# Windowed attention, two routed experts and a SiLU feed-forward: attention in single precision, and x rows kept whole for the gate and the experts

## The chip, the cores and the metric

One core of one Trainium2 chip. The metric is the time on the device in microseconds (us); of several runs the median is taken.

## The reference, cut to what matters

Shapes: 2 batches, 8 heads, 768 positions, 64 per head; 1536 tokens of 512; 8 experts of 512x1024x512; a feed-forward of 512x2048x512. All inputs and the output are float32.

```python
scores = q @ k.T / sqrt(64)
keep = (pos_k < 4) | ((0 <= pos_q - pos_k) & (pos_q - pos_k < 128))
a = softmax(where(keep, scores, -1e9))
x = (a @ v) with heads side by side           # 1536 x 512
noisy = x @ w_gate + log1p(exp(x @ w_noise)) * noise
top2, weights = the two best of 8 experts, softmax over the two
x = sum over the two of weight * (relu(x @ w1[e]) @ w2[e])
h = x @ w_in
out = (h * sigmoid(h)) @ w_out
```

## The kernel before

Products on TensorE (PE) are made of half-precision numbers: each operand is scaled by a power of two and split into a high and a low half, and three products (high by high, high by low, low by high) are added up. What bears on the change:

- **Attention.** Two heads make a pair (8 pairs), two tiles of 128 queries of both heads a group (3 groups in a pair, 24 in all). Per pair `measure_qk` (DVE, L1150 to L1156) takes the largest of q, k and v, POOL reduces it over the partitions, `scale_qk` makes the powers of two. PE turns q and k (`turn`, L620), ACT and DVE write the two halves (`copy_turned` L906, `split_turned` L1177), v is split by `split_v` (L939, L1206). Per group PE makes the scores (`score`: a NEG row by one single-precision product, L646, and three products for each, L625 to L627); ACT copies the own tile to `comb` (L912), DVE lays the tile before over it where the mask says so and takes the maximum (`merge`, L1138, L1145); ACT makes four exponentials (L922) and the high half of the probabilities (L928); POOL the low half (`probs_low`, L515); PE turns both halves (`turn_probs`, L665, L670); DVE masks them (`mask_turned`, L1183 to L1185); PE multiplies by v (`attend`: sink keys L682, tiles L690 and L692); DVE divides (`normalise`, L1192 to L1197).
- The pairs run in a loop whose body is written out by hand, two pairs a turn; each engine goes through its own list in order and waits on semaphores. The lists interleave group g of a pair with group 2 of the pair before and with the turns for the next pair.
- **Gate pass.** When all x is there, a loop over 12 token tiles splits x (ACT L983, DVE L1321), stores both halves to DRAM (SP L421), turns eight half tiles (PE L727), copies them (DVE L1314) and makes the gate logits by 12 products (L735 to L737). Then DVE sorts out the routing (L1333 to L1420), and POOL gathers rows of x by token for the first slots (L541).
- **Experts.** 128 sorted rows make a slot. PE, for slot s: `up` (96 products, L775 to L777), turns of the rows of slot s + 2 (L727), `down` of slot s - 1 (24 products, L788 to L790). ACT copies the turned rows (`copy_xT`, L1019), which lets `up` of slot s + 2 go. ACT and DVE write the hidden halves (L1014, L1427). At the first slot of an expert the next expert's w1 is measured (L1215) and split (ACT L946, DVE L1244), at its last slot the next w2. The w2 of the first expert is measured and split after the routing.
- **Feed-forward.** 12 tiles, two halves of 1024. Per tile DVE adds up two gathered rows (`combine`, L1497, L1499), ACT and DVE split the sum (L1055, L1502), PE turns eight half tiles, DVE copies them (L1507, L1509).

Of the kernel before, what the change touches and what calls it, by code (L numbers as in the profile page):

```python
# [26 lines left out]
ds = bass.ds  # L27

P = 128
NEG = -2.0 ** 127  # L30
TINY_QK = 2.0 ** -30
TINY = 1e-30
EXPONENT = 0x7F800000
CONSTS = 39
# [16 lines left out]
def build(nc, q, k, v, w_gate, w_noise, noise, w1, w2, w_in, w_out, out):  # L51
# [12 lines left out]
    W = P + SINKS  # L64
    DC, FC = DM // P, F // P
# [5 lines left out]
    xs = nc.dram_tensor("x_split", [TOK, 2 * DM], F16, kind="Internal").ap()  # L71
# [3 lines left out]
    with ctx:  # L75
# [11 lines left out]
        identh = sb("identh", [P, P], F16)  # L87
        ones = sb("ones", [P, P], F32)
        onesh = sb("onesh", [P, P], F16)
        trih = sb("trih", [P, P], F16)  # L90
        neg_row = sb("neg_row", [P, P], F32)
        prev_mask = sb("prev_mask", [P, 4, P], I8)
        own_t = sb("own_t", [P, P], F16)
        prev_t = sb("prev_t", [P, P], F16)
        sink_add = sb("sink_add", [P, 2, NI, SINKS], F32)
        counts_i = sb("counts_i", [P, 2 * P], I32)
# [5 lines left out]


        x2T = sb("x2T", [P, 2 * DC, TOK], F16)
        arena = x2T[:].rearrange("p c t -> p (c t)").bitcast(F32)
        NQ = NI * P
        used = [0]

        def carve(n):
            used[0] += n  # L110
            assert used[0] <= DC * TOK
            return arena[:, used[0] - n:used[0]]

        q_sb = [carve(NQ).rearrange("p (i t d) -> p i t d", i=NI, t=2) for _ in range(2)]
        k_sb = [carve(NQ).rearrange("p (i t d) -> p i t d", i=NI, t=2) for _ in range(2)]
        qT, kT = (carve(S).bitcast(F16).rearrange("p (n s) -> p n s", n=2) for _ in range(2))
        probs = [carve(4 * W).rearrange("p (h w) -> p h w", h=4) for _ in range(2)]
        v_sb = [sb(f"v_sb{n}", [P, NI, 2, D], F32) for n in range(2)]
        v_sink = [sb(f"v_sink{n}", [4 * SINKS, 4, D + 1], F32) for n in range(2)]
        comb = sb("comb", [P, 2, NI, W], F32)  # L120

        qk_abs = [sb(f"qk_abs{n}", [P, 3], F32) for n in range(2)]
        qk_all = [sb(f"qk_all{n}", [P, 3], F32) for n in range(2)]
        qk_least = sb("qk_least", [P, 3], F32)
        qk_tmp = sb("qk_tmp", [P, 3], F32)
        qk_pow = sb("qk_pow", [P, 3], F32)
        qk_scale = [sb(f"qk_scale{n}", [P, 3], F32) for n in range(2)]
        qk_unit = [sb(f"qk_unit{n}", [P, 1], F32) for n in range(2)]
        raw_max = sb("raw_max", [P, 4], F32)
        neg_max = [sb(f"neg_max{n}", [P, 4], F32) for n in range(2)]  # L130
        own_p = sb("own_p", [P, 4, P], F32)
        prev_p = sb("prev_p", [P, 4, P], F32)
        own_h, prev_h = (a[:].rearrange("p a b -> p (a b)").bitcast(F16).rearrange("p (n b) -> p n b", n=8)
                         for a in (own_p, prev_p))
        sink_h = sb("sink_h", [4 * SINKS, 2, P], F16)
        sums = sb("sums", [P, 4], F32)
        rsums = sb("rsums", [P, 4], F32)
        v_most = sb("v_most", [P, 1], F32)
        x_sb = sb("x_sb", [P, PAIRS, NI, P], F32)


        stage = [sb(f"stage{n}", [P, UN], F32) for n in range(2)]
        w1_ring = sb("w1_ring", [P, 2, 2, UN], F16)
        w2_ring = sb("w2_ring", [P, 2, 2, UN], F16)

        halves = w1_ring[:, 1].rearrange("p s n -> p (s n)")
        taken = [0]

        def carve_half(n, partitions=P):
            taken[0] += n  # L150
            assert taken[0] <= 2 * UN
            return halves[0:partitions, taken[0] - n:taken[0]]

        v_hl = [carve_half(4 * NI * (D + 1)).rearrange("p (s i t d) -> p s i t d", s=2, i=NI, t=2) for _ in range(2)]
        v_sink_hl = [carve_half(8 * (D + 1), 4 * SINKS).rearrange("p (s h d) -> p s h d", s=2, h=4) for _ in range(2)]
        p_hl = [carve_half(8 * P).rearrange("p (s h j) -> p s h j", s=2, h=4) for _ in range(2)]
        sink_hl = [carve_half(8 * SINKS).rearrange("p (s h j) -> p s h j", s=2, h=4) for _ in range(2)]
        w_abs = sb("w_abs", [P, 2], F32)
        w_absr = sb("w_absr", [P, 2], F32)
# [5 lines left out]
        y_unscale = sb("y_unscale", [P, E + 1], F32)  # L165
# [4 lines left out]
        wg_s = sb("wg_s", [P, 2, DC, 2 * E], F16)  # L170
        noise_sb = sb("noise_sb", [P, NT, E], F32)
        small = sb("small", [P, 18], F32)
        x2_split = sb("x2_split", [P, 2 * DM], F16)
        xT_g = [sb(f"xT_g{n}", [P, 2 * DC, P], F16) for n in range(2)]
# [23 lines left out]
        used[0] = 0  # L198
        RING = 2 * B
        x_split = [carve(DM).bitcast(F16) for _ in range(RING)]  # L200
# [13 lines left out]

        rows = [xT_g[n][:].rearrange("p c t -> p (c t)") for n in range(2)]
        row_col = sb("row_col", [P, 1], I32)
        xT = [sb(f"xT{n}", [P, 2 * DC, P], F16) for n in range(2)]
        h_hi = sb("h_hi", [P, 2, FC, P], F16)
        h_lo = sb("h_lo", [P, 2, FC, P], F16)
# [5 lines left out]
        x2 = sb("x2", [P, DM], F32)  # L225

        gate_h = [comb[:].rearrange("p t i w -> p (t i w)")[:, n * 4 * P:(n + 1) * 4 * P] for n in range(2)]
        act_h = [own_p[:].rearrange("p a b -> p (a b)"), prev_p[:].rearrange("p a b -> p (a b)")]
# [4 lines left out]
        PT_ps = pb("PT_ps", [P, 4, P], F32)  # L233
        SO_ps = pb("SO_ps", [P, 2, 512], F32)
        O_ps_bank = pb("O_ps", [P, 512], F32)
        PT_h = PT_ps[:].rearrange("p a b -> p (a b)").bitcast(F16).rearrange("p (n b) -> p n b", n=8)
        ST_ps = SO_ps[0:4 * SINKS, 1, 3 * P:4 * P].bitcast(F16).rearrange("p (s j) -> p s j", s=2)
        O_ps = O_ps_bank[:, P:P + 4 * (D + 1)]
        SINK_ps = SO_ps[:, :, 0:NI * SINKS].rearrange("p t (i s) -> p t i s", i=NI)
        G_ps = PT_ps[:].rearrange("p a b -> p (a b)")[:, 0:NT * 2 * E].rearrange("p (t e) -> p t e", e=2 * E)  # L240
        XT_ps2 = [S_ps[0][:, n, :].bitcast(F16).rearrange("p (c t) -> p c t", t=P) for n in range(2)]
        RANK_ps = SO_ps[:, 0, 0:E * NT].rearrange("p (e t) -> p e t", e=E)
        TOTAL_ps = SO_ps[:, 1, 0:E * NT].rearrange("p (e t) -> p e t", e=E)
        TOKEN_ps = SO_ps[:, 0, 256:256 + COLS]
        H_ps = [S_ps[0], SO_ps]
        Y_ps = [O_ps_bank[:], PT_ps[:].rearrange("p a b -> p (a b)")]
        XT_ps = [S_ps[1][:, n, :].bitcast(F16).rearrange("p (c t) -> p c t", t=P) for n in range(2)]


        consts, sinks_clear = sem("consts"), sem("sinks_clear")  # L250
        q_in = [sem(f"q_in{n}") for n in range(2)]
        v_in = [sem(f"v_in{n}") for n in range(2)]
        q_turned, k_turned = sem("q_turned"), sem("k_turned")
        qT_ready, kT_ready = sem("qT_ready"), sem("kT_ready")
        qT_split, kT_split = sem("qT_split"), sem("kT_split")
        qk_maxed, qk_reduced, qk_step, qk_scaled = sem("qk_maxed"), sem("qk_reduced"), sem("qk_step"), sem("qk_scaled")
# [81 lines left out]
        def gate_tiles(engine, body):  # L338

            for r in range(RING):  # L340
                body(0, r)
            with engine.Fori(1, NT // RING) as m:
                for r in range(RING):
                    body(m, r)
# [1258 lines left out]
```

## Time and profile before

| | us |
|---|---|
| median of 3 runs | 918.64 (917.21 to 924.24) |
| span of the profiled execution | 916.1 |
| attention and gate pass, to the logits | 0 to 281.24 |
| routing, first gathers, first slot | 281.24 to 322.63 |
| experts from the second slot | 322.63 to 627.46 |
| feed-forward, with the sums before it | 627.46 to 916.1 |

The span runs from the first to the last instruction of one execution. In the rows below a timeline line reads: start, us, engine, line, operation, output<-inputs, partitions and elements, how many; in square brackets the idle time before and who ended it. PEclk is the granted share of TensorE's full clock (1.00 is 2.4 GHz, 0.50 is 1.2 GHz). A busy PE is not PE at its peak, since the ends of matmuls are modelled.

### The profile page before, as it was taken

The numbers are of one execution on the slowest core, as the hardware profiler recorded it, in microseconds if no ns is written. First come the engines' busy times: TensorE is split into PE (matmuls) and PEld (weight loads), VectorE is DVE, ScalarE is ACT, GpSimd is POOL, SyncE is SP. The second block draws the span as 40 slices with busy tenths as digits, with TensorE's granted clock in tenths as the row PEclk, the third lists the DMA queues.
The fourth block names the chain that finished last, engine by engine and source line by source line (L and its number), as shares of the span: only waits on it lengthen the run. The fifth ranks groups of instructions, "written<-read, shape, count | busy, mean of one in ns | idle before, by whom it ended". The sixth has DMA issues, their size and how long they took to land.

```text
span 916.1 us, 23093 instructions
## 1 busy us (share of the span) xinstructions
PE 728.0 (79%) x8386; PEld 539.5 (59%) x8387; DVE 560.7 (61%) x980; ACT 343.4 (37%) x534; POOL 124.1 (14%) x223
## 2 busy tenths in 40 slices
PE   1256654656462499999999999993799999999998
PEld 1245533445251477777777777771677777677775
DVE  1576566764679677786666757784766765233332
ACT  0454243542342253554444444451525353222221
POOL 3101111011100311211202020112312110000000
PEclk9775556575556689999999999997799999999999
DMA  9622202200021364452617262544412010000000
GB/s 238 186 53 45 43 18 52 52 0 1 1 82 58 127 214 145 146 180 98 229 55 236 66 215 81 182 143 160 156 38 69 23 47 1 1 24 34 23 24 35
DMA packets 69021, 82.01 MB, mean 90 GB/s; under 512 B 42544, under 2 KB 42544, under 8 KB 68976
## 3 DMA queue, kind: packets, MB, share of 16 engines
q1 hardware_dynamic: 57936, 59.55, 20.8%
q0 software_dynamic: 4400, 14.42, 5.3%
q10 hardware_dynamic: 6640, 7.42, 2.3%
q8 instruction: 30, 0.49, 0.2%
q14 instruction: 15, 0.12, 0.0%
HBM read 65.91 MB, written 15.47 MB: 89 GB/s over the span
## 4 chain that ended last, share of the span: by engine, by line
PE 51%; DVE 19%; issue 14%; ACT 6%; DMA 3%; POOL 3%; ACTq 1%; DVEq 1%; POOLq 0%; SPq 0%
PE S_ps L775 4%; PE S_ps L777 4%; PE S_ps L776 4%; PE SO_ps L775 4%; PE SO_ps L776 4%; PE SO_ps L777 4%; PE O_ps L789 4%; PE O_ps L790 4%; PE O_ps L788 4%; PE PT_ps L790 3%; PE PT_ps L789 3%; PE PT_ps L788 3%; DVE w_abs L1215 3%; ACT w_ring L946 2%; PE O_ps L682 1%
## 5 line engine op out<-in xcount | busy, mean ns | idle before, releaser
L775 PE MATMUL SO_ps<-xT,w_ring 128*128 128x128 f16 x832 | 143.0, 221 | 6.7 <-ACT xT L1019 4.2
L775 PE MATMUL S_ps<-xT,w_ring 128*128 128x128 f16 x832 | 144.8, 222 | 3.7 <-DVE xT L1507 2.2
L776 PE MATMUL S_ps<-xT,w_ring 128*128 128x128 f16 x832 | 144.7, 222 | 0.0
L777 PE MATMUL S_ps<-xT,w_ring 128*128 128x128 f16 x832 | 144.6, 222 | 0.0
L776 PE MATMUL SO_ps<-xT,w_ring 128*128 128x128 f16 x832 | 142.9, 221 | 0.0
L777 PE MATMUL SO_ps<-xT,w_ring 128*128 128x128 f16 x832 | 142.8, 221 | 0.0
L946 ACT ACTIVATE w_ring<-stage,w_scale 128x1024 f32 (+1 forms) x80 | 85.3, 1137 | 98.4 <-DVE w_scale L1229 63.4
L1244 DVE SCALAR_TENSOR_TENSOR w_ring<-stage,w_scale,w_ring 128x1024 f32 (+1 forms) x80 | 97.5, 1280 | 5.9 <-ACT w_ring L946 3.9
L1215 DVE TENSOR_REDUCE w_abs<-stage 128x1 f32<-128x4096 f32 x20 | 88.3, 4417 | 17.1 <-issue 17.1
L775 PEld LDWEIGHTS SO_ps<-xT,w_ring 128*128 128x128 f16 x832 | 82.2, 99 | 12.5 <-issue 9.3
L775 PEld LDWEIGHTS S_ps<-xT,w_ring 128*128 128x128 f16 x832 | 82.8, 100 | 8.5 <-issue 2.8
L776 PEld LDWEIGHTS S_ps<-xT,w_ring 128*128 128x128 f16 x832 | 82.9, 100 | 2.4
L776 PEld LDWEIGHTS SO_ps<-xT,w_ring 128*128 128x128 f16 x832 | 82.2, 99 | 1.8
L777 PEld LDWEIGHTS S_ps<-xT,w_ring 128*128 128x128 f16 x832 | 82.9, 100 | 0.0
L777 PEld LDWEIGHTS SO_ps<-xT,w_ring 128*128 128x128 f16 x832 | 82.2, 99 | 0.0
L788 PE MATMUL O_ps<-w_ring,h_hi 128*128 128x512 f16 x208 | 78.8, 379 | 0.0
L789 PE MATMUL O_ps<-w_ring,h_hi 128*128 128x512 f16 x208 | 78.8, 379 | 0.0
L790 PE MATMUL O_ps<-w_ring,h_lo 128*128 128x512 f16 x208 | 78.8, 379 | 0.0
L788 PE MATMUL PT_ps<-w_ring,h_hi 128*128 128x512 f16 x208 | 78.8, 379 | 0.0
L789 PE MATMUL PT_ps<-w_ring,h_hi 128*128 128x512 f16 x208 | 78.8, 379 | 0.0
L790 PE MATMUL PT_ps<-w_ring,h_lo 128*128 128x512 f16 x208 | 78.8, 379 | 0.0
L665 PE MATMUL PT_ps<-identh,w_ring 128*128 128x128 f16 x192 | 23.6, 300 | 52.6 <-POOL w_ring L515 52.6
(241 smaller groups left out, 1362.3 us busy)
## 6 DMA issues: line engine op xcount, KB each, us to landing
stage<-in_moe_w SPq DMA_DIRECT2D x16, 2048.0 KB
y_sorted<-y_sb ACTq DMA_DIRECT2D x28, 256.0 KB
stage<-in_moe_w_in SPq DMA_DIRECT2D x2, 2048.0 KB
stage<-in_moe_w_out SPq DMA_DIRECT2D x2, 2048.0 KB
x2T<-in_q SPq DMA_DIRECT2D x16, 192.0 KB, 3.4
x2T<-in_k SPq DMA_DIRECT2D x16, 192.0 KB, 3.7
v_sb<-in_v SPq DMA_DIRECT2D x16, 192.0 KB
x_split<-x2T SPq DMA_DIRECT2D x12, 256.0 KB, 2.0
```

What stands on the lines that cost most here:

```text
L665: pe.transpose(PT_h[:, 4 * part + ht, :], p_hl[gp][:, part, ht, :], identh[:])
L682: pe.matmul(O_ps, sink_h[:, a, :], v_sink_hl[par][:, b].rearrange("p a b -> p (a b)"), start=(k == 0), stop=False, skip_group_check=True)
L775: pe.matmul(h, w_hi_c, xT[parity][:, c, :], start=(c == 0), stop=False)
L776: pe.matmul(h, w_hi_c, xT[parity][:, DC + c, :], start=False, stop=False)
L777: last = pe.matmul(h, w1_v2[:, ring, 1, c, f * P:(f + 1) * P], xT[parity][:, c, :], start=False, stop=(c == DC - 1))
L788: pe.matmul(Y_ps[parity], h_hi[:, parity, f, :], w_hi_f, start=(f == 0), stop=False)
L789: pe.matmul(Y_ps[parity], h_hi[:, parity, f, :], w_lo_f, start=False, stop=False)
L790: last = pe.matmul(Y_ps[parity], h_lo[:, parity, f, :], w_hi_f, start=False, stop=(f == FC - 1))
L946: act.activation(dst[:, part], stage[kind][:, part], ACT.Copy, scale=w_scale[:, kind:kind + 1])\
L1215: dve.tensor_reduce(w_abs[:, kind:kind + 1], stage[kind][:], X, ALU.max, apply_absolute_value=True)\
L1244: last = dve.scalar_tensor_tensor(lo[:, part], stage[kind][:, part], w_scale[:, kind:kind + 1], hi[:, part], ALU.mult, ALU.subtract)
```

## The change

- q, k, v, the probabilities and x stay in float32. No halves are made in attention: `measure_qk`, `scale_qk`, `copy_own`, `split_turned`, `split_v`, `probs_low` and POOL's part per group go. Each product is one single-precision matmul.
- Scores are masked where they stand in PSUM (`merge` writes into `S_ps`), and the four exponentials read PSUM. Two score banks, `S_ps[0]` and `S_ps[1]`, alternate by group.
- The 24 groups are one list without a loop: PE makes the scores of group n + 1, turns the probabilities of n, attends n - 1, turns a chunk of q and k (four tiles) for a later pair, and turns x of n - 2 for the gate. Sink scores are made once a pair: 12 products of 4 columns.
- The gate pass goes: x is turned by group (`turn_x`, `copy_x`), and the logits of a group of a closing pair (the last pair of a batch) are made by 8 single-precision products.
- The first w1 and w2 are measured in four parts each within attention.
- x is stored to DRAM as float32 rows. A slot's rows are turned by four single-precision turns; ACT writes their high half and DVE, at the end of its slot, the low half, which now lets `up` go.
- In the feed-forward PE turns the sum itself; the split comes behind the turn.

```diff
-                pe.matmul(dst, qT[h, 0, queries], kT[h, 0, keys], start=True, stop=False)
-                pe.matmul(dst, qT[h, 0, queries], kT[h, 1, keys], start=False, stop=False)
-                return pe.matmul(dst, qT[h, 1, queries], kT[h, 0, keys], start=False, stop=True)
...
+                            last = pe.matmul(S_ps[n % 2][:, t, o:o + 2 * P], qT[par][h, i * P:(i + 1) * P],
+                                             kT[par][h, (i - 1) * P:(i + 1) * P], start=True, stop=True)
...
+            for n in range(NG + 3):
+                if n + 1 < NG:
+                    score(n + 1)
+                    if (n + 1) % GROUPS == 0:
+                        score_sinks((n + 1) // GROUPS)
+                if n < NG:
+                    turn_probs(n)
+                if 1 <= n <= NG:
+                    attend(n - 1)
+                if n + 4 < 3 * PAIRS:
+                    turn_chunk(n + 4, TX_ps[:, 0, :])
+                if n >= 3 and closes_batch(n - 3):
+                    gate_logits(n - 3)
+                if 2 <= n < NG + 2:
+                    turn_x(n - 2)
...
+            for n in range(NG + 1):
+                if n + 1 < NG:
+                    merge(n + 1)
+                if n < NG:
+                    mask(n)
+                if n >= 1:
+                    normalise(n - 1)
...
-                act.activation(xT[parity][:], XT_ps[parity], ACT.Copy).then_inc(xT_ready, 1)
+                act.activation(xT[parity][:, 0:DC, :], XT_ps[parity], ACT.Copy, scale=one(X_SCALE)).then_inc(xT_hi, 1)
...
+            def copy_xT_lo(s, parity):
+                dve.wait_ge(xT_hi, s + 1)
+                dve.scalar_tensor_tensor(xT[parity][:, DC:2 * DC, :], XT_ps[parity], one(X_SCALE), xT[parity][:, 0:DC, :],
+                                         ALU.mult, ALU.subtract).then_inc(xT_ready, 1)
...
                     with dve.If(last == 1):
                         split_lo(1, e + 1, other)
+                    copy_xT_lo(s + 2, parity)
...
             split_lo(0, 0, 0, range(2, PARTS))
-            measure_weights(1, 0)
+            copy_xT_lo(0, 0)
             split_lo(1, 0, 0)
+            copy_xT_lo(1, 1)
             slot(0, 0)
...
-                pe.wait_ge(x2l_ready, t + 1)
-                turn_split(XT_ps[parity], x2_split).then_inc(turned2, 1)
+                pe.wait_ge(combined, t + 2)
+                turn_split(XT_ps[parity], x2[parity][:]).then_inc(turned2, 1)
```

PE before, inside a pair: the turns of a group's probabilities (L665, L670), q's turns for the next pair (L620), then the group's products with v.

```order
L665 MATMUL PT_ps<-identh,w_ring 128x128 x8
L670 MATMUL SO_ps<-identh,w_ring 16x128 x2
L620 MATMUL S_ps<-ident,x2T 128x128 x6
L682 MATMUL O_ps<-w_ring,sink_h 128x260 x3
L692 MATMUL O_ps<-w_ring,own_p 128x65 x3
L690 MATMUL O_ps<-w_ring,prev_p 128x65
```

PE now, the end of one group and most of the next: `rings`, `silu_space` and `x2T` are the stores in which float32 probabilities, v and q/k lie; L557 is a chunk of q and k, L644 x, L576 scores, L599 and L607 probabilities, L621 to L630 products with v.

```order
L630 MATMUL O_ps<-rings 128x65
L557 MATMUL TX_ps<-ident,x2T 128x128 x4
L644 MATMUL TX_ps<-ident,x_sb 128x128 x2
L576 MATMUL S_ps<-x2T 128x256 x4
L599 MATMUL PT_ps<-ident,silu_space 128x128 x4
L607 MATMUL TX_ps<-ident,sink_e 128x128
L621 MATMUL O_ps<-silu_space,rings 128x260
L628 MATMUL O_ps<-rings 128x65
L630 MATMUL O_ps<-rings 128x65
```

The turns of half tiles are halved in number, the scores of the next group stand ahead of a group's turns, and the turns of x are now among them.

DVE before, the end of an expert's slot: the last part of a weight split (L1244), then the next branch (L1434 belongs to the slot after the last).

```order
L1244 ISA
L1244 SCALAR_TENSOR_TENSOR w_ring<-stage,w_scale,w_ring 128x1024
L1463 UNCONDITIONAL_BRANCH
L1466 COMPARE_AND_BRANCH
L1433 REGISTER_ALU
L1434 ISA
L1434 TENSOR_REDUCE y_abs<-y_sb 128x1
```

DVE now, the same place; `turned_space` holds the hidden halves and the turned rows.

```order
L1141 SCALAR_TENSOR_TENSOR rings<-stage,w_scale,rings 128x1024
L1316 UNCONDITIONAL_BRANCH
L1281 REGISTER_ALU
L1282 SCALAR_TENSOR_TENSOR turned_space<-S_ps,small,turned_space 128x512
L1301 UNCONDITIONAL_BRANCH
L1320 COMPARE_AND_BRANCH
L1286 REGISTER_ALU
L1287 ISA
L1287 TENSOR_REDUCE y_abs<-y_sb 128x1
```

The low half of the turned rows (L1282) stands behind the weight split, as the last piece of work of the slot.

## Rows read from the trace of the kernel before

**Rows 1.** Page part 1: busy time, share of the span and instructions of each engine

```profile
PE 728.0 (79%) x8386; PEld 539.5 (59%) x8387; DVE 560.7 (61%) x980; ACT 343.4 (37%) x534; POOL 124.1 (14%) x223
```

**Rows 2.** Stages of core 0: us, busy by engine (instructions), PEclk, DMA share, GB/s

```profile
15.68:281.24 265.56, 149.15 (x1784) 112.57 (x1784) 165.63 (x360) 107.30 (x217) 35.46 (x58) 0.63 0.22 61
...
306.71:322.63 15.92, 8.74 (x112) 8.31 (x113) 8.97 (x11) 6.49 (x8) 3.87 (x5) 0.71 0.50 181
322.63:627.46 304.83, 304.72 (x3480) 224.44 (x3480) 215.26 (x289) 134.49 (x169) 44.74 (x69) 0.99 0.46 157
...
644.56:916.10 271.54, 263.25 (x2976) 192.57 (x2976) 134.70 (x204) 88.46 (x132) 23.63 (x31) 0.99 0.12 39
```

**Rows 3.** PE group L665 up to 320 us, with its idle time and releaser

```profile
L665 PE MATMUL PT_ps<-identh,w_ring 128*128 128x128 f16 x192 | 23.6, 300 | 52.6 <-POOL w_ring L515 52.6
```

**Rows 4.** Timeline, PE: single-precision products of L646 (start, us, instructions)

```profile
111.13 0.96 PE L646 MATMUL S_ps<-neg_row,ones 64*128 64x128 f32 x3
...
111.88 0.42 PE L646 MATMUL S_ps<-neg_row,ones 64*128 64x128 f32 x1
...
138.67 0.59 PE L646 MATMUL S_ps<-neg_row,ones 64*128 64x128 f32 x3
...
139.10 0.27 PE L646 MATMUL S_ps<-neg_row,ones 64*128 64x128 f32 x1
```

**Rows 5.** The same two moments as stretches, with the granted clock

```profile
111.10:112.10 1.00, 1.00 (x11) 0.97 (x11) 0.69 (x3) 0.00 (x0) 0.00 (x0) 0.50 1.14 236
138.60:139.20 0.60, 0.60 (x13) 0.55 (x11) 0.39 (x2) 0.00 (x0) 0.00 (x0) 1.00 1.15 260
```

**Rows 6.** Timeline, PE: single-precision turns (L620) and half-precision score products

```profile
101.95 1.54 PE L620 MATMUL S_ps<-ident,x2T 128*128 128x128 f32 x6
...
113.88 0.50 PE L627 MATMUL S_ps<-x2T 64*128 64x256 f16 x2
114.10 0.50 PE L625 MATMUL S_ps<-x2T 64*128 64x256 f16 x2
```

**Rows 7.** DVE groups by line and form up to 320 us: busy, mean ns

```profile
L1138 DVE COPY_PREDICATED comb<-prev_mask,S_ps 128x512 f32<-128x512 int8 x24 | 17.1, 713 | 5.2 <-ACT comb L912 5.0 <-DVE wg_s L1268 0.2
L1145 DVE TENSOR_REDUCE raw_max<-comb 128x4 f32<-128x528 f32 x24 | 16.9, 703 | 0.8
...
L1197 DVE TENSOR_TENSOR x_sb<-O_ps,rsums 128x256 f32<-128x256 f32 x12 | 5.1, 424 | 0.4
```

**Rows 8.** Stretches around a rise and a fall of the granted clock

```profile
190.90:194.31 3.41, 3.28 (x28) 2.48 (x25) 2.54 (x6) 2.63 (x8) 0.76 (x2) 0.50 0.00 0
...
201.10:204.50 3.40, 0.64 (x12) 0.34 (x8) 3.29 (x8) 2.79 (x7) 0.00 (x0) 1.00 0.00 0
204.60:215.00 10.40, 2.26 (x27) 1.61 (x27) 3.74 (x9) 2.40 (x6) 1.30 (x3) 0.50 0.01 2
```

**Rows 9.** Timeline, PE: turns in half and in single precision before the rise

```profile
191.35 1.04 PE L665 MATMUL PT_ps<-identh,w_ring 128*128 128x128 f16 x8
...
192.64 1.54 PE L620 MATMUL S_ps<-ident,x2T 128*128 128x128 f32 x6
```

**Rows 10.** Timeline, POOL and ACT: second gather landed; copies of the turned rows

```profile
313.56 0.18 POOL L539 COPY row_col<-slot_token 128x1 int32<-128x1 int32 x1 [6.89 <-DMA xT_g<-x_split,row_col]
...
321.27 1.93 ACT L1019 ACTIVATE xT<-S_ps 128x1024 f16<-128x1024 f16 x2
```

**Rows 11.** Timeline, DVE: first instructions of the two slots after heavy ones

```profile
434.75 1.28 DVE L1427 SCALAR_TENSOR_TENSOR h_lo<-S_ps,h_hi 128x512 f16<-128x512 f32 x2
...
448.69 1.28 DVE L1427 SCALAR_TENSOR_TENSOR h_lo<-SO_ps,h_hi 128x512 f16<-128x512 f32 x2
```

**Rows 12.** Timeline, PE: first product of the two up passes that need xT

```profile
435.14 0.23 PE L775 MATMUL SO_ps<-xT,w_ring 128*128 128x128 f16 x1
...
446.13 0.22 PE L775 MATMUL S_ps<-xT,w_ring 128*128 128x128 f16 x1
```

**Rows 13.** DVE weight measurements between 330 and 620 us, by line

```profile
L1215 DVE TENSOR_REDUCE w_abs<-stage 128x1 f32<-128x4096 f32 x14 | 61.9, 4420 | 16.9 <-issue 16.9
```

More of the change, by code:

```diff
@@ L144, in build @@
[L144 to L155, printed above, removed]
@@ L374, in before, with pair_of, closes_batch, closed @@
-        def before(m, par):
-            return (m, 0) if par == 1 else (m - 1, 1)
-        def ends(m):
-            return isinstance(m, int) and m == PAIRS // 2 - 1
-        def first_pair(m, par):
-            return isinstance(m, int) and m == 0 and par == 0
+        def pair_of(n):
+            return n // GROUPS, n % GROUPS
+        def closes_batch(n):
+            return (n // GROUPS) % PB == PB - 1
+        def closed(n):
+            return sum(closes_batch(i) for i in range(n + 1))
@@ L608, in _ @@
         def _(pe):
-            def turn(src, m, par, n, ready):
-                pair = 2 * m + par
-                dst = S_ps[buffer(par, n)][:].rearrange("p a b -> p (a b)")
-                if n == 0:
-                    pe.wait_ge(q_in[par], 64 * m + 64)
-                if not (isinstance(m, int) and m == 0 and par == 0):
-                    pe.wait_ge(merged, GROUPS * pair - 1 + n)
-                for i in range(NI):
-                    last = pe.transpose(dst[:, i * P:(i + 1) * P], src[par][:, i, :, :].rearrange("p t d -> p (t d)"), ident[:])
-                last.then_inc(ready, 1)
@@ new lines, in gate_logits @@
+            def gate_logits(n):
+                m, g = pair_of(n)
+                b = m // PB
+                pe.wait_ge(x_copied, n + 1)
+                pe.wait_ge(sinks_copied, min(n + 4, NG))
+                if closed(n - 1):
+                    pe.wait_ge(logits_copied, closed(n - 1))
+                if n == GROUPS * PB - GROUPS:
+                    pe.wait_ge(gate_in, 32)
+                for ii in range(2):
+                    i = 2 * g + ii
+                    for j in range(DC):
+                        last = pe.matmul(LG_ps[:, 2 * E * ii:2 * E * ii + 2 * E], xT_rows[b][:, j, i * P:(i + 1) * P],
+                                         wg[:, j, :], start=(j == 0), stop=(j == DC - 1))
+                last.then_inc(gated, 1)
@@ L740, in gate_tile @@
[L740 to L752 removed]
+                for c in range(DC):
+                    last = pe.transpose(dst[:, c, :], src[:, c * P:(c + 1) * P], ident[:])
@@ L944, in split_hi, with copy_logits @@
+            def copy_logits(n):
+                m, g = pair_of(n)
+                t = NI * (m // PB) + 2 * g
+                act.wait_ge(gated, GROUPS * (m // PB) + g + 1)
+                act.activation(logits[:, t:t + 2, :].rearrange("p t e -> p (t e)"), LG_ps, ACT.Copy).then_inc(logits_copied, 1)
+            def split_hi(kind, e, dst, some=range(PARTS)):
                 act.wait_ge(w_scaled[kind], e + 1)
-                for part in parts(UN):
+                for n in some:
+                    part = parts(UN)[n]
```

853 lines of the change are left out of this document (360 added, 493 removed).

## The prediction

> **What bounds the kernel now.** I read the page's busy shares first, then the stages, then in each stage what PE waits for. PE is busy 79% of the span [rows 1], but unevenly. In attention with the gate pass it is busy 149 of 266 us and is granted 0.63 of its clock; from the second slot on it is busy 304.7 of 304.8 us at full clock, and the feed-forward looks much the same [rows 2]. So an operation taken from another engine is worth something in attention, and in the expert stage only if it makes PE wait. Inside attention the turns of the probabilities wait 52.6 us for POOL's low halves [rows 3], one step of a chain through ACT, POOL, PE and DVE that each group runs through almost alone.
>
> **Attention, part by part.** The change removes the halves and the chain's POOL step, and with two score banks and the next group's scores issued ahead the chain of one group lies beside PE's work for others. What is left is whether an engine is full.
>
> PE's prices. A single-precision product is recorded as two passes. Two such products start four passes from 111.13 to 111.88 and, at another time, from 138.67 to 139.10 [rows 4], at 1.2 and 2.4 GHz [rows 5]: 0.188 and 0.108 us a pass, which is the load of 128 columns of weights. Columns: six turns of 128 single-precision columns take 1.54 us at 1.2 GHz, so (1.54 - 0.42)/5 = 0.22 each (0.42 is the record of a single one [rows 4]); half-precision products of 256 columns follow each other in 0.22, two heads side by side in the two halves of the array [rows 6]. So a pass needs twice the time per column: 0.44 us for 256 columns at 1.2 GHz, 0.22 at 2.4.
>
> Per group then, at 2.4 GHz (1.2 GHz in brackets): scores, four products of two passes of 256 columns, heads side by side, 4 x 0.22 + 0.1 = 1.0 (1.9). Eleven turns (5 of probabilities, 4 of q and k, 2 of x) at 0.11: 1.2 (2.4). Products with v: sinks 2 x 0.22, then eight products of 65 columns, 16 loads x 0.108, together 2.2 (3.9). Sink scores, 24 loads a pair, a third of 2.6: 0.9 (1.5). Sum 5.3 (9.7); with waits between pieces I take 5.5 (10.0). Logits: 6 groups x 16 loads = 10 us (18).
>
> DVE per group: predicated copy 0.71, maximum 0.70, normalising 0.42 [rows 7], two maskings of 512 elements at about 0.68 (an estimate from the same rows: 256 take 0.42, 528 take 0.70), four small ones near 0.2: 4.0 us, and 4.5 with the per-pair work. That these now read and write PSUM in place no row shows; a predicated copy that reads PSUM is the 0.71, and I price it the same, with 1.0 as the upper end and no gain below. So DVE lies beside PE at 2.4 GHz with 1 us to spare, and POOL has nothing to do.
>
> The clock decides, since 24 groups are 132 us or 240 us. Before one rise PE was busy 3.28 of 3.41 us at 0.50, from 191.35 on with turns alone, eight in half and six in single precision among them [rows 8, 9]; then it had 1.00. Before a fall it was busy 0.64 of 3.40 us [rows 8]. The new list gives PE work without a break also at 1.2 GHz, so the clock should rise within the first two groups (9 us lost) and stay but for the sink scores: 2.6 us a pair in which hardly a column streams. I take a fall in every second pair and 8.5 us until it is back, half of it lost: 17 us. Bounds: no fall at all (169 us in sum), never a rise (289).
>
> Start: PE waits for POOL's constants until 15.68, where the first stage of [rows 2] begins; larger fills add about 1, the first merge and exponentials about 5, so 21. End: last product by v, division, turn, logits, 6. Sum 21 + 132 + 10 + 6 + 9 + 17 = 195 us against 281: **-86 us** (169: -112; 289: +8).
>
> The Trainium skill (TensorE: Matmul & The Clock Gate, Part 4: PE-mode transpose) says that turning does not count towards the full clock as other matmul work does. Before the rise in [rows 8, 9] turns took the last 2.8 of 3.4 us, so this trace does not bear the rule out. By the rule the attention stage would rest nearer its 289.
>
> **Routing and first slot.** The routing itself is the same. The second gather lands by 313.56; the copies of the two slots come at 321.27 only [rows 10], because ACT first splits w2, which DVE has just measured. That measurement now lies in attention. Turn 0.9, high half 0.6, low half 0.7 after 313.56 give 316 for the second `up`, against 322.63: **-6.6 us**. If the w2 split still stood in front it would be 0.
>
> **Experts.** PE's products are the same, four single-precision turns cost what eight half ones did. But `xT_ready` moves from ACT to the end of DVE's slot, behind measuring and splitting weights; behind it on DVE stand the next slot's hidden low halves, which PE's `down` needs. Where an expert's last slot and the next one's first follow each other, DVE finishes the first of the two at 434.75, just ahead of the `up` at 435.14, and the second at 448.69, when the `up` that now depends on it had begun at 446.13 [rows 11, 12]. That lag of 2.56 cost nothing so far, because ACT had copied the rows long before. Now it is a wait of PE: 2.56 + 2 x 0.7 for the new operation in both slots (two of the like form take 1.28 [rows 11], and a wait on ACT comes to each) + 0.1 = 4.1 us. Fourteen weight measurements between 330 and 620 are seven such pairs [rows 13]: 29 us. A stall of 4 us can also cost PE its clock; the stretch with the two stalls before 322.63 was granted 0.71 [rows 2]. I take 1.2 us a time, 8 together: **+37 us**. From below: DVE's idle time ahead of the measurements, 16.9 us over fourteen [rows 13], is 1.2 each; if it closed up, 7 x (4.1 - 2.4) = 12 us remain. From above: twice the stall in clock lost as I take, 4.1 + 2.4 each, 45. Nothing else covers it: ACT is shorter, but waits for DVE in these slots.
>
> **Feed-forward.** For the first tile ACT's and DVE's splits, 512 elements each like those of [rows 11], some 0.7, leave the front of the chain, and an ACT copy of that size comes behind the turn, about -1; later DVE has one such operation less per tile, worth perhaps another 1: **-2 us** (0 to -4).
>
> **Sum.** 916.1 - 86 - 6.6 + 37 - 2 = 858.5 us of span. The span shown is 2.5 us below the median of the runs, so I add 2.5: 861 us.
>
> **Rivals.**
> - *The clock stays low in attention* (chance 0.12). Then 8 - 6.6 + 37 - 2 = +36: 955 us, slower. For it: before, that stage had 0.63 although PE was busy much of the time, and products of 65 columns stream in less than their load takes. Against it: those 0.63 come with real idle time, as in [rows 8]. It decides where a group needs more than 9 us on average: attention then lasts over 253 us and no longer pays the 28 us of the other stages. The skill's rule on turning, named above, would come to this case.
> - *The experts don't wait* (0.20). If DVE's slots close up or the lag hides, 37 falls away: 824 us. For it: light slots give DVE time back. Against: the two heavy slots stand next to each other, with none between.
> - *The two heads' single-precision scores don't run side by side* (0.13). In [rows 4] the loads of both heads follow each other one by one. Then scores take 0.9 more per group, +21: 882 us.
> - *The change doesn't do what it says*: a wait in the new list ties the groups together again, for instance the products by v on the sink scores of the next pair or a late load of q and k behind 4 MB of weights. I give it 0.05, near 900.
>
> **How the numbers follow.** The forecast has 0.50, with 845 to 880 as its own range. Low end: the experts don't wait (824) and half of the 26 us of clock losses don't come, 808 with a little for the feed-forward. High end: the clock low for three quarters of attention (259 us, +64) and the experts at their 45 (+8), 935. Below 1% (9 us) a run tells nothing from no change. Slower by over 1% is the first rival and a little for mishaps, 0.14; within 1% 0.04; faster 0.82.
>
> **What would show it.** Right: PE over 90% busy from about 20 to 190 us with a granted clock near 0.9; a group every 5.5 us, 7.2 where sink scores stand; POOL idle in attention; the second `up` 34 us after the logits; before every `up` two slots after an expert's first, PE waiting some 4 us for DVE's low half of xT; the feed-forward unchanged. Wrong: PE with gaps in attention that end on DVE or ACT (then a chain bounds, not PE), 0.50 as its clock there, or PE at 100% through the experts.

## The result and the profile after

The changed kernel takes 842.34 us (median of four runs, 839.14 to 844.82); the kernel before, with a fourth run beside it, 921.30 us (917.21 to 924.24). The ratio is 0.915, with a 95% interval from 0.911 to 0.920. The profiled execution has a span of 842.1 us. In two of the runs below one execution of four took far longer at a lower clock (976.94 and 1280.65 us); their medians are of the other three.

The page of the changed kernel, parts 1 and 2 (the digits are busy tenths and the granted clock in 40 equal slices):

```profile
PE 737.7 (88%) x7578; PEld 560.9 (67%) x7579; DVE 505.2 (60%) x875; ACT 294.8 (35%) x528; POOL 88.8 (11%) x157
...
PE   3999999824698989899898989856999999999998
...
PEclk8999578956699999999999999997999999999999
```

PE is now busy for 88% of the span, against 79% in [rows 1]. What is lost shows as a lower clock in the fifth to seventh slice, as the routing in the ninth to eleventh, and as an 8 in every second slice of the experts, where PE had no break before [rows 2].

The stages of the changed kernel, to be held against [rows 2] (columns as there):

```profile
15.60:174.73 159.13, 148.43 (x1100) 129.51 (x1100) 103.87 (x249) 64.16 (x206) 2.44 (x8) 0.83 0.42 104
174.73:218.50 43.77, 10.93 (x135) 9.62 (x135) 35.23 (x101) 11.21 (x16) 6.50 (x9) 0.58 0.33 121
218.50:560.13 341.63, 312.37 (x3372) 225.69 (x3372) 230.19 (x309) 126.22 (x168) 44.84 (x68) 0.98 0.39 134
560.13:842.10 281.97, 260.91 (x2928) 191.69 (x2928) 135.45 (x210) 90.09 (x134) 28.71 (x40) 0.98 0.14 43
```

| stage, us | before | after | change | foretold |
|---|---|---|---|---|
| to the logits | 281.2 | 174.7 | -106.5 | -86 |
| logits to second `up` | 41.4 | 43.8 | +2.4 | -6.6 |
| second `up` to last `down` | 304.8 | 341.6 | +36.8 | +37 |
| the rest | 288.6 | 282.0 | -6.7 | -2 |
| span | 916.1 | 842.1 | -74.0 | -57.6 |

**Attention.** PE is busy there as long as before, 148.4 us against 149.2 [rows 2], in a stage 106 us shorter: what went is its waiting, 116 us before and 11 now, and part of the low clock (0.63 before, 0.83 now). How much of this comes from the halves that are no longer made and how much from the new order of the list, no run separates. PE against clock, in four stretches of the changed kernel:

```profile
22.80:84.30 61.50, 60.91 (x547) 53.75 (x548) 47.99 (x115) 32.02 (x107) 0.00 (x0) 1.00 0.75 200
84.30:111.60 27.30, 26.32 (x145) 23.27 (x141) 12.19 (x26) 7.04 (x25) 0.00 (x0) 0.56 0.25 48
111.60:159.00 47.40, 43.95 (x324) 37.52 (x324) 37.80 (x84) 20.30 (x62) 0.77 (x2) 0.86 0.03 9
159.00:174.73 15.73, 12.68 (x75) 11.52 (x74) 2.70 (x16) 2.78 (x7) 0.35 (x1) 0.73 0.28 78
```

For 61 us PE is busy 99% at full clock: the chain through four engines is gone, and PE is what binds. Then comes a long stretch near half clock, which begins in the groups with the first batch's gate logits. Pieces of one group at full clock, from PE's timeline (eight score products, four turns of probabilities), and the 24 sink products of a pair as a stretch of L589 alone:

```profile
58.53 0.66 PE L599 MATMUL PT_ps<-ident,silu_space 128*128 128x128 f32 x4
...
62.11 1.13 PE L576 MATMUL S_ps<-x2T 64*128 64x256 f32 x8
```

```profile
118.60:120.02 1.42, 1.42 (x24) 1.41 (x24) 1.00 0.05 12
```

The scores are 1.1 us, as priced: the two heads run side by side. So do the sink products, which were priced one load after the other at 2.6 us. The gate logits of a group, and what PE does next:

```profile
89.06 1.86 PE L659 MATMUL TX_ps<-wg,rings 128*128 128x16 f32 x16
91.41 0.45 PE L644 MATMUL TX_ps<-ident,x_sb 128*128 128x128 f32 x1 [0.49 <-ACT logits L878]
```

From the start of the logits to the next turn of x it is 2.35 us, of which 0.49 are a wait for ACT's copy of the logits.

**Experts.** What PE waits for between 218.5 and 560.1 us (in total, how often, the longest; the 3.3 is the gap that ends at 218.5 with the second `up`):

```profile
PE S_ps L712 <- DVE turned_space L1282: 11.5, 5, 2.6
PE TX_ps L712 <- issue: 8.9, 7, 3.3
PE TX_ps L712 <- DVE turned_space L1282: 3.9, 2, 2.0
PE S_ps L712 <- issue: 3.9, 8, 0.7
PE TX_ps L712 <- DVE turned_space L1275: 3.9, 5, 1.1
```

Every gap but one of 0.6 us stands ahead of an `up` (L712). Almost half of the sum ends on DVE's low half of the turned rows (L1282). The rest, under "issue" for the most part, had no place in the prediction: gaps of up to 1.2 us at slots whose rows had been ready for 7.5 to 9.5 us.

### The profile page after: what moved, and what is told of

Its sections match the earlier page's. It is cut to its first block, busy times and chain, and to the rows that moved or that the text cites. A ratio compares the mean times of both kernels' runs of the same rounds, so it can differ in the third digit from the quotient of the medians.

```text
span 842.1 us, 21308 instructions
## 1 busy us (share of the span) xinstructions
PE 737.7 (88%) x7578; PEld 560.9 (67%) x7579; DVE 505.2 (60%) x875; ACT 294.8 (35%) x528; POOL 88.8 (11%) x157
## 4 chain that ended last, share of the span: by engine, by line
PE 65%; DVE 12%; issue 9%; ACTq 3%; ACT 3%; DVEq 3%; DMA 2%; POOL 2%; POOLq 0%
PE TX_ps L712 4%; PE S_ps L712 4%; PE TX_ps L713 4%; PE TX_ps L714 4%; PE S_ps L713 4%; PE S_ps L714 4%; PE PT_ps L725 4%; PE PT_ps L727 4%; PE O_ps L727 4%; PE O_ps L725 4%; PE PT_ps L726 4%; PE O_ps L726 4%; DVE w_abs L1107 4%; DVE rings L1141 3%; PE S_ps L576 2%
## 5 line engine op out<-in xcount | busy, mean ns | idle before, releaser
L712 PE MATMUL S_ps<-turned_space,rings 128*128 128x128 f16 x832 | 146.7, 224 | 19.0 <-DVE turned_space L1282 13.4
L712 PE MATMUL TX_ps<-turned_space,rings 128*128 128x128 f16 x832 | 143.4, 221 | 19.5 <-issue 8.9
L713 PE MATMUL S_ps<-turned_space,rings 128*128 128x128 f16 x832 | 146.6, 224 | 0.0
L714 PE MATMUL S_ps<-turned_space,rings 128*128 128x128 f16 x832 | 146.5, 224 | 0.0
L713 PE MATMUL TX_ps<-turned_space,rings 128*128 128x128 f16 x832 | 143.3, 221 | 0.0
L714 PE MATMUL TX_ps<-turned_space,rings 128*128 128x128 f16 x832 | 143.2, 221 | 0.0
L884 ACT ACTIVATE rings<-stage,w_scale 128x1024 f32 (+1 forms) x80 | 85.6, 1137 | 63.8 <-DVE w_scale L1126 41.8
L712 PEld LDWEIGHTS S_ps<-turned_space,rings 128*128 128x128 f16 x832 | 83.5, 100 | 27.4 <-issue 23.7
L712 PEld LDWEIGHTS TX_ps<-turned_space,rings 128*128 128x128 f16 x832 | 82.3, 99 | 28.1 <-issue 20.6
L1141 DVE SCALAR_TENSOR_TENSOR rings<-stage,w_scale,rings 128x1024 f32 (+1 forms) x80 | 97.6, 1280 | 5.6 <-ACT rings L884 4.3
L1107 DVE TENSOR_REDUCE w_abs<-stage 128x1 f32<-128x4096 f32 x18 | 79.5, 4418 | 15.5 <-issue 15.4
L713 PEld LDWEIGHTS S_ps<-turned_space,rings 128*128 128x128 f16 x832 | 83.5, 100 | 1.3
L714 PEld LDWEIGHTS S_ps<-turned_space,rings 128*128 128x128 f16 x832 | 83.6, 100 | 0.0
L713 PEld LDWEIGHTS TX_ps<-turned_space,rings 128*128 128x128 f16 x832 | 82.3, 99 | 1.2
L714 PEld LDWEIGHTS TX_ps<-turned_space,rings 128*128 128x128 f16 x832 | 82.4, 99 | 0.0
L725 PE MATMUL PT_ps<-rings,turned_space 128*128 128x512 f16 x208 | 78.8, 379 | 0.6 <-issue 0.6
L725 PE MATMUL O_ps<-rings,turned_space 128*128 128x512 f16 x208 | 78.8, 379 | 0.0
L727 PE MATMUL O_ps<-rings,turned_space 128*128 128x512 f16 x208 | 78.8, 379 | 0.0
L726 PE MATMUL PT_ps<-rings,turned_space 128*128 128x512 f16 x208 | 78.8, 379 | 0.0
L727 PE MATMUL PT_ps<-rings,turned_space 128*128 128x512 f16 x208 | 78.8, 379 | 0.0
L726 PE MATMUL O_ps<-rings,turned_space 128*128 128x512 f16 x208 | 78.8, 379 | 0.0
L1374 DVE SCALAR_TENSOR_TENSOR silu_space<-S_ps,silu_space 128x512 f32<-128x512 f32 x24 | 16.3, 691 | 57.1 <-ACT silu_space L975 57.1
```

Source lines behind the costliest of these rows:

```text
L712: pe.matmul(h, w_hi_c, xT[parity][:, c, :], start=(c == 0), stop=False)
L713: pe.matmul(h, w_hi_c, xT[parity][:, DC + c, :], start=False, stop=False)
L714: last = pe.matmul(h, w1_v2[:, ring, 1, c, f * P:(f + 1) * P], xT[parity][:, c, :], start=False, stop=(c == DC - 1))
L725: pe.matmul(Y_ps[parity], h_hi[:, parity, f, :], w_hi_f, start=(f == 0), stop=False)
L726: pe.matmul(Y_ps[parity], h_hi[:, parity, f, :], w_lo_f, start=False, stop=False)
L727: last = pe.matmul(Y_ps[parity], h_lo[:, parity, f, :], w_hi_f, start=False, stop=(f == FC - 1))
```

## The experiments

All times are medians of four runs, or of the three named above; ratios are to the kernel before on the same chip.

**1. The low half early, and the reads of PE's sequencer.** Between the last products of one slot and the first of the next, PE's sequencer reads four numbers from a table in memory. The change gave these reads limits (`min_val`, `max_val`), in a line that the list of the change above leaves out:

```diff
-return entry(pe, T_EXPERT, s), entry(pe, T_PARITY, s)
+return entry(pe, T_EXPERT, s, E), entry(pe, T_PARITY, s, 1)
```

The starts of a slot's reads in the traces of the sequencer (us):

```
before, no limits        454.33  454.79  455.26  455.73
changed, all limited     375.89  376.67  377.41  378.17
run with ring unchecked  335.56  336.31  336.78  337.52
```

A limited read takes 0.75 us to the next, an unlimited one 0.47. From the branch ahead of them to the first load of weights for the `up` the sequencer needs 3.7 to 4.1 us now, where it doesn't wait for rows, and 2.6 to 3.2 before, while PE still works off 2.9 to 3.6 us of products that it has been given. Two edits, tried alone and together:

```diff
 hidden(s, parity)
+copy_xT_lo(s + 2, parity)
...
     split_lo(1, e + 1, other)
-copy_xT_lo(s + 2, parity)
```

> DVE writes the low half of the turned rows (L1282) straight behind the hidden low halves of its slot, ahead of measuring and splitting weights. Theory A (the low half at the end of DVE's slot binds the experts: from an expert's first heavy slot on, DVE's chain of two heavy slots takes 37.1 us where PE alone needs 33.0): this chain goes, the ten gaps of PE that end on L1282 (17 us) vanish, but the 0.7 to 0.8 us at the other slots, which end on PE's own sequencer, now show at nearly every slot (about 26 x 0.72 = 19 us instead of 29 in all); with the two clock falls of the stage some 10 to 14 us are won: 828 to 832 us. Theory B (the gaps come from the sequencer alone): 842 us, unchanged. Rival C (another thing of DVE's slot binds, such as the hidden low halves): 840 to 846 us, the gaps now ending on L1275.

```diff
-return entry(pe, T_EXPERT, s, E), entry(pe, T_PARITY, s, 1)
+return entry(pe, T_EXPERT, s, E), entry(pe, T_PARITY, s)
```

> PE reads the ring of a slot (two of its four table reads a slot) without the limits that the change added. Each read with limits takes 0.75 us on PE's sequencer, each one without took 0.47 before; so 0.56 us less a slot. Theory A (DVE's chain binds from an expert's first heavy slot to its late up): only the gaps outside that chain shrink, about one or two a expert, 7 to 12 x 0.56 = 4 to 7 us: 835 to 838 us, with the gaps that end on L1282 grown. Theory B (the sequencer's reads make most gaps): 26 x 0.56 = 15 us, 827 us. Rival: the reads cost nothing, 842 us.

> Both edits of the two other runs of this call. If DVE's late low half and PE's checked reads are the two causes of the experts' loss, and each hides the other, together they give more than the sum of the two alone: PE's gaps fall from 29 us to about 26 x 0.16 = 4 us and the two clock falls go, 26 to 30 us in all: 812 to 817 us. If the two are independent, the sum of the single gains, 825 us. If something else binds the experts, over 830 us.

| | us | ratio [95%] | second `up` to last `down` |
|---|---|---|---|
| changed kernel | 842.34 | 0.915 [0.911, 0.920] | 341.6 |
| low half early | 828.67 | 0.901 [0.898, 0.904] | 327.6 |
| ring unchecked | 837.77 | 0.914 [0.909, 0.919] | 335.8 |
| both | 809.29 | 0.883 [0.877, 0.888] | 311.2 |

PE's waits in the same stage with the ring unchecked alone, and then with both edits:

```profile
PE S_ps L712 <- DVE turned_space L1282: 15.6, 5, 3.2
PE TX_ps L712 <- DVE turned_space L1282: 7.1, 5, 3.2
PE TX_ps L712 <- issue: 4.9, 7, 2.7
```

```profile
PE TX_ps L712 <- issue: 5.1, 8, 2.8
PE TX_ps L712 <- DVE turned_space L1275: 1.1, 2, 0.5
PE TX_ps L712 <- DVE turned_space L1282: 0.3, 1, 0.3
```

Theory A holds. Quicker reads alone gave 5.8 us of the stage, and the gaps that end on L1282 grew from 15.4 to 22.7 us: what PE gained at one slot it waited for at the next. The low half early gave 14.1: the gaps that end on L1282 fell to 2.9 us, and the "issue" gaps stayed. Both together gave 30.4, ten more than the sum (and 809.29 us in all, 3 us under the range that I had put down). The chain can be read off one expert, from the first product of the `up` in its first heavy slot to that of the `up` that waits (the changed kernel, then the run with quicker reads):

```profile
319.05 0.23 PE L712 MATMUL TX_ps<-turned_space,rings 128*128 128x128 f16 x1 [0.82 <-issue]
...
356.11 0.23 PE L712 MATMUL S_ps<-turned_space,rings 128*128 128x128 f16 x1 [1.83 <-DVE turned_space L1282]
```

```profile
315.80 0.23 PE L712 MATMUL TX_ps<-turned_space,rings 128*128 128x128 f16 x1 [0.29 <-issue]
...
352.86 0.23 PE L712 MATMUL S_ps<-turned_space,rings 128*128 128x128 f16 x1 [2.99 <-DVE turned_space L1282]
```

37.06 us in both, where three slots of PE alone are 33.0: DVE's two heavy slots set this time, and 4.1 us are lost however PE's gaps lie within it. The three slots up to each of the six other waits of this kind take 36.8 to 37.3 us in both traces, but for one with a fall of the clock (38.8).

**2. The third gather.** SP holds the load of the second expert's w2:

```diff
 sp.wait_ge(w_lo[1], e)
+sp.wait_ge(turned, 3)
 sp.dma_start(stage_v[1], w2_v[ds(e, 1), :, :, :]).then_inc(staged[1], 16)
```

> SP holds the load of the second expert's w2 until the rows of the third slot have been gathered and turned. Theory (this load of 2 MB, which the earlier splitting of w2 lets go at 205.27, collides with the third gather, 7 us where it took 3.4 before, and the second up, which stands behind that slot's turns on PE, comes late by it): the second up 3.5 us earlier, 838 to 839 us. Rival (the second up waits for PE's sequencer on entering the loop, and the gather is covered): 842 us. Rival (the held load is late for the next measurement): above 843 us.

837.68 us, ratio 0.912 [0.907, 0.917], too close to the changed kernel for the time to say; the stage does. Start of the third gather, and the POOL instruction that follows its landing: before, changed, load held (with SP's load of w2 in the last two):

```profile
314.01 0.97 POOL L541 DMA_INDIRECT xT_g<-x_split,row_col  x1 [0.27 <-POOL row_col L539]
...
317.46 1.19 POOL L554 COPY row_col<-slot_token 128x1 int32<-128x1 int32 x1 [2.12 <-DMA xT_g<-x_split,row_col]
```

```profile
205.27 0.38 SPq L399 DMA_DIRECT2D stage<-in_moe_w  x1
...
206.53 0.97 POOL L478 DMA_INDIRECT rows<-x_rows,row_col  x1 [0.27 <-POOL row_col L476]
214.14 0.18 POOL L490 COPY row_col<-slot_token 128x1 int32<-128x1 int32 x1 [6.64 <-DMA rows<-x_rows,row_col]
```

```profile
209.54 0.38 SPq L400 DMA_DIRECT2D stage<-in_moe_w  x1
...
203.73 0.97 POOL L479 DMA_INDIRECT rows<-x_rows,row_col  x1 [0.27 <-POOL row_col L477]
208.41 0.18 POOL L491 COPY row_col<-slot_token 128x1 int32<-128x1 int32 x1 [3.71 <-DMA rows<-x_rows,row_col]
```

3.5 us, 7.6 and 4.7: the collision is real and costs 3 of the 3.4 us by which the second `up` now comes earlier (40.4 us behind the logits; 43.1 to 44.3 in the ten profiles without this edit).

**3. Attention's clock.** The changed kernel was run again beside three edits.

> The changed kernel as it is, for the three others of this call to be held against on one chip: 840 to 844 us; logits done at 174 to 175 us, with the granted clock at 0.50 for some 37 us between 80 and 150 us.

It took 843.24 us (0.917 [0.913, 0.921]), logits done at 171.3, 3 us earlier than expected. Between 80 and 150 us the clock fell at 83.5, 90.3 and 121.0 only (31 us at 0.50); the fall at 142.3 of the first profile is not in every execution.

```diff
-for i in range(NI):
+for i in 2 * list(range(NI)):
```

> PE makes the sink scores of each pair twice (24 products more a pair, into the same places). Theory (PE binds attention wherever its clock is full, so what it does more is paid in full): 8 x 1.44 = 11.5 us more, and the clock does not fall at pairs whose group does not also wait for DVE; with one or two more falls of 3.4 us each, 12 to 19 us. The step of the prediction that sink scores pull the clock down by themselves in every second pair: at least four falls more among the first four pairs, 25 us or more. Rival (DVE binds the group and PE waits for it): under 4 us.

865.70 us (0.940 [0.935, 0.945]), logits at 199.8. Stretches around the sink products of the second pair, which run from 28.4 to 31.5 us (those of the first lie in the start):

```profile
28.00:30.90 2.90, 2.84 (x49) 2.50 (x46) 1.81 (x4) 0.33 (x2) 0.00 (x0) 1.00 0.91 197
30.90:41.10 10.20, 10.20 (x50) 8.83 (x49) 3.93 (x11) 2.41 (x8) 0.00 (x0) 0.50 0.85 241
```

PE never waits here, so PE does bind. But against what I expected the clock fell towards the end of the sink products of this pair and of each of the next three (at 51.4, 71.9 and 92.3, 10.2 us each time), with PE busy throughout: the step of the prediction holds for 3 us of them, and the kernel has 1.4.

Next, the groups whose logits are made are cut to those of the last pair (`closes_batch`):

```diff
-return (n // GROUPS) % PB == PB - 1
+return n // GROUPS == PAIRS - 1
...
+step(dve.memset(logits[:], 0.0))
```

> The gate logits of the first batch are left out (they are set to 0, so that the routing of its 768 tokens follows from the noise alone; the stages behind attention can differ in their slots and are not compared). Theory (the products of 16 columns by which the logits are made pull the clock down): no fall between 84 and 112 us; the logits of the second batch come 3 x (2.35 + 0.49) = 8.5 us earlier by the work itself and 10 to 13 us by the clock: done at 151 to 156 us instead of 174.8. Rival (the clock falls there for another reason, such as the sink scores of group 14): 166 us.

Logits at 154.6 (823.73 us in all). The same stretch as in the changed kernel, now at full clock:

```profile
84.30:111.60 27.30, 26.61 (x243) 23.34 (x243) 25.38 (x57) 14.10 (x48) 0.00 (x0) 1.00 0.25 49
```

So the products of 16 columns, with the wait behind each group of them, bring that fall: without them the logits come 16.7 to 20.2 us earlier than in the two profiles of the changed kernel (a difference that holds the other falls too), where they are 7 us at full clock (3 x 2.35; the 0.49 of the expectation is already in the 2.35). This was then turned into an edit that keeps them, with a table of tiles by group:

```diff
+GATE = {12: [0], 13: [1], 15: [2], 16: [3], 18: [4], 19: [5], 24: [6, 7], 25: [8, 9], 26: [10, 11]}
...
-if n >= 3 and closes_batch(n - 3):
+if n in GATE:
     gate_logits(n - 3)
```

> The gate logits of the first batch are made tile by tile, 8 products of 16 columns a time (1.2 us) in groups 12, 13, 15, 16, 18 and 19, instead of 16 a time (2.35 us) in groups 12, 13 and 14. Theory (a stretch of 2.4 to 3 us in which hardly a column streams pulls the clock down, one of half the length does not): no fall between 84 and 112 us, the logits of the second batch done 9 to 12 us earlier (163 to 166 us), 831 to 834 us. Rival (the amount of such work within some groups decides, not how long a piece is): the falls stay, spread over more groups, 838 to 846 us.

829.22 us (0.904 [0.900, 0.908]), logits at 161.1, both a little better than expected, but one fall is left where the theory had none:

```profile
84.30:107.50 23.20, 21.78 (x209) 19.82 (x208) 19.19 (x42) 10.60 (x36) 0.00 (x0) 1.00 0.29 54
107.50:117.80 10.30, 10.30 (x45) 8.75 (x44) 6.03 (x13) 3.19 (x11) 0.00 (x0) 0.50 0.00 0
```

The logits come 6.5 us behind those of the run without the first batch's, which has one fall of 10.2 us too: so the same products now cost no more than their own work. The waits for ACT's copy alone are not what brought the long fall, since there are six of them here instead of three. Whether the shorter pieces do it or the longer stretches between them was not separated.

The fall at 107.5 starts 0.3 us behind the seventh pair's sink products. The one of the run without the first batch's logits (119.1) and those of the changed kernel at 121.8 and 142.3 also start within 3.4 us behind sink products, and at each PE waits for 0.5 to 1.5 us near by. In the second to fifth pair, without such a wait, sink products of the same length bring no fall.

The quarters of the first weights, away from DVE's measuring of v:

```diff
+groups = [k for k in range(NG - 12, NG) if k % GROUPS != 1]
+if n in groups:
+    measure_part(*spread[groups.index(n)])
```

> DVE measures the eight quarters of the first w1 and w2 in the groups 12, 14, 15, 17, 18, 20, 21 and 23, so never in a group where it measures v too; before it did so in groups 16 and 19, just ahead of PE's waits of 0.7 and 1.5 us in groups 17 and 20, behind the sink scores, from which the clock falls at 121.8 and 142.3. Theory (the falls come where PE waits for DVE next to the sink scores): both falls go, 2 x 3.4 us and the waits of 2.2 us: 7 to 9 us less than the changed kernel. Rival (sink scores with turns alone make the clock fall): the falls stay, 1 to 2 us less. Rival (the quarter in group 23 comes late for the scale of w2): no gain or a loss of 1 to 3 us.

840.56 us (0.913 [0.909, 0.917]): a miss. The fall at 121 went, but the scale of w1 now stood right behind its last quarter, so DVE waited for POOL, and through ACT's copy PE waited ahead of the last pair's sink products, where the clock fell at 134.9:

```profile
PE TX_ps L589 <- ACT x2T L847: 3.3, 1, 3.3
```

The same with the quarters one group earlier and the scale three groups behind the last of them:

> As the run that measured the quarters of the first weights elsewhere, which moved DVE's wait for POOL's reduction ahead of group 19 and so made a new wait of PE of 3.3 us; now the quarters stand in groups 11, 12, 14, 15, 17, 18, 20 and 21, and the scale of w1 is made three groups after its last quarter, when POOL is long done. Theory (PE waits for DVE next to sink scores make the falls at 121.8 and 142.3): no wait of PE over 0.5 us between 112 and 150 us, no fall there, 5 to 9 us less than the changed kernel (834 to 838). Rival (those falls come without any wait): they stay, 841 to 843.

837.43 us (0.912 [0.907, 0.916]), logits at 170.6. The fall at 121.8 went; one at 135.7 stayed, behind a wait of 0.7 us for ACT and the sink products that follow it. With the changed kernel's own falls differing between executions, this edit can't be told from no change, and what brings a fall there, the sink products, the waits or both, is left open.

**4. All together.**

> All edits together: the low half early, the unchecked ring reads, the held load of w2, the weights measured elsewhere and the logits by tile. If each cause is its own: 809 (the first two together) less 3 to 4 (held load), 5 to 9 (measured elsewhere) and 9 to 12 (logits): 785 to 792 us. If the causes in attention overlap (one fall, two reasons): 793 to 800 us.

794.89 us, ratio 0.867 [0.862, 0.871], faster than both kernels. The time lies in the range of the second case, but that the gains overlap is not shown. By stages the second `up` comes 39.6 us behind the logits, 4.5 less than in the run with the first two edits, and attention ends 3.7 us ahead of the run with the logits by tile alone; the weights measured elsewhere gave 0.7 to 4.1 alone, and not the 5 to 9 of the expectation. Its stages:

```profile
15.60:157.38 141.78, 132.54 (x1100) 117.11 (x1100) 103.48 (x249) 64.74 (x209) 1.65 (x7) 0.93 0.47 116
157.38:196.96 39.58, 10.78 (x134) 9.47 (x135) 30.77 (x96) 10.64 (x14) 6.20 (x8) 0.59 0.24 79
196.96:508.00 311.04, 306.68 (x3372) 221.36 (x3372) 232.43 (x314) 125.11 (x168) 45.90 (x69) 1.00 0.44 154
508.00:790.10 282.10, 261.09 (x2928) 191.89 (x2928) 135.43 (x210) 90.06 (x134) 28.68 (x40) 0.97 0.14 43
```

## Why the prediction was right, and where it was off

The sign, the range (808 to 935) and the order of the terms were right; 842 lies 3 us under the forecast's own range. Of the 16.4 us of span that were missed, attention gave 20.5 and the last stage 4.7 in the kernel's favour, the second `up` 9.0 against it.

- **Attention, -86, was -106.5: mechanism right, four terms mis-sized.** The turns of the first group's probabilities began at 21.3 us, near the 21 foretold, but by luck: PE started at 9.69 and not at 15.68, while a wait of 3.5 us ahead of its fourth chunk of turns and half clock from 16.0 to 22.8 took what that gave. A group took 4.65, 4.59 and 5.29 us in turn, 4.84 on average, where I took 5.5: scores 1.06, products with v 2.2 and turns 1.35 came as priced, but "sink scores, 24 loads a pair, a third of 2.6" were 1.4 a pair, since the two heads' loads run side by side there too, and the 0.2 for waits between pieces was not needed. That is 16 of the 20 us. The logits took 2.35 us a group and not 1.7, 4 us the other way: the products cost what was priced, but PE's wait for their copy was put at nothing. The clock and the end were put at 32 us and took the remaining 23: the clock was full from 22.8 us on, so the 9 us for its rise were not lost on top of the start, and a fall lasted 10.2 us where I took 8.5 until it is back. That it should "stay but for the sink scores" missed the costliest piece: from the second to the fifth pair no fall came; the run with the sinks twice, near the length that I had given them, shows the fall at each. The long one came from the gate logits, as the two runs on them show. Later falls stand behind sink products, but with waits of PE beside them.
- **The Trainium skill's rule on turning** (TensorE: Matmul & The Clock Gate, Part 4: PE-mode transpose) would have put attention near 289 us (the terms named add up to 285), and it ended at 174.7. Turns are 1.35 of 4.84 us a group and the clock stayed at 1.00 for 61 us with them; so they are no bar here. That they can bring the clock up, against the rule, shows at the start of the changed kernel's second profile: PE's first work is twelve turns and nothing else, 0.21 us apart where later ones stand 0.11 apart, and the granted clock is recorded as 1.00 from 11.80 on, just ahead of the first score product. (In the profile with both edits of the experts the same turns did not bring it; it rose at 21.3.)

```profile
9.06 1.11 PE L557 MATMUL TX_ps<-ident,x2T 128*128 128x128 f32 x4 [9.06 <-POOL ident L422]
...
11.81 0.38 PE L573 MATMUL S_ps<-x2T 64*128 64x128 f32 x2
```

- **Routing, -6.6, was +2.4.** The step that failed is "Turn 0.9, high half 0.6, low half 0.7 after 313.56 give 316 for the second `up`". On PE the turns of the third slot stand between the first and the second `up`, so the third gather counts. Before, it hid behind ACT's late copies [rows 10]. Now the earlier split of w2 frees its stage, SP's next 2 MB start at 205.27, and the gather takes 4 us longer than before; holding the load takes 3 of them back. Behind the turns the sequencer's reads add 3.3 us. A piece that comes earlier on one engine started a transfer that took the gain away.
- **Experts, +37, was +36.8: the chain right, its picture not whole, and so near a number luck.** The lag of 2.56 us with two low halves did become 4.1 us an expert, as the 37.06 against 33.0 shows. But the prediction gave the rest, 8 us, to the clock, which fell only twice in the stage, for 3.4 us each, and saw PE wait "some 4 us" at one slot an expert; the gaps lie at nearly every slot, 28.8 us ahead of `up`s without the 3.3 ahead of the second, because the checked reads, an edit of one line that I did not price, take more than the time for which PE's queue is filled. The two sizes that were off cancel: with the ring unchecked, so with two of the four reads as they were before, the stage is 31.0 us longer than before, and the reads add the 5.8 that the clock did not take.
- **The Trainium skill** (DMA: Bandwidth & Descriptors, Latency and other measured facts) gives a table read (`tensor_load`) a floor of about 600 ns. Here one unlimited read follows the next in 0.47 us, a limited one in 0.75, so for plain reads the measurement is lower.
- **Feed-forward, -2, was -6.7**, outside my 0 to -4. The step that was too small is "perhaps another 1" for the tiles: the first half of them gave 3.6, since PE no longer waits there for DVE's copies behind the split (ten tiles from `up` to `up` took 112.9 us and now take 109.8). The shorter front gave 3.1 and not 1; in it DVE waits 0.24 us for POOL's reduction (at 570.73) where it waited 2.49 before (at 640.42). Why POOL's reduction comes sooner was not tried.
- **The rivals.** "The clock stays low in attention" fell: PE holds 1.00 for 61 us. "The two heads' single-precision scores don't run side by side" fell with the 1.13 us of scores. "The experts don't wait" fell: PE waits there for 28.8 us; it was attention that brought the time 19 us below the forecast.

## What to carry to other kernels

When an operation moves to the end of a busy engine's slot, follow the chain over two heavy slots in a row, not over one; and look for a second cause before undoing the first, since each hides the other's gain. An edit of control code is an edit of the sequencer's time: where PE's queue covers 3 us of it, as here, 0.9 us more shows in nearly every slot. When work is moved forward, ask which buffer it frees and what transfer that starts.

## What I had not expected of the hardware

- Single-precision products of 4 columns on the two halves of the array overlap: their 24 passes take 1.42 us, 0.06 each, where the gate's 16 passes with 128 rows start 0.11 us apart.
- A limited table read costs PE's sequencer 0.28 us more than a plain one.
- A gather of 128 rows of 2 KB takes 3.5 to 3.8 us (the first and third before, the first now) and 7.2 to 7.9 us where a load of 2 MB starts with it or within 1.3 us ahead of it (the second before, the second and third now).
- With PE busy 2.84 of 2.90 us at full clock, most of it products of 4 columns, the granted clock fell to 0.50 right behind; with half of these it did not in the second to fifth pair.
